# Layer two in three groups of 512 tokens, with the clip ahead of the exponential and other orders in the front

### Which function is being tuned?

```python
# attention, for every step t
m_new = np.maximum(f_gate + m, i_gate)
f_stab = np.exp(f_gate + m - m_new)
i_stab = np.exp(i_gate - m_new)
C = f_stab * C + i_stab * outer(v, k)
n = f_stab * n + i_stab * k
y = sigmoid(o_gate) * (C @ q) / max(abs(n . q), 1)
# layer one
h = x @ w_in
x = (h - np.tanh(h)) @ w_out
# layer two
h = x @ w_in
sp = np.where(h > 20.0, h, np.log1p(np.exp(np.minimum(h, 20.0))))
out = (h * np.tanh(sp)) @ w_out
```

### Which lines change?

Five things are changed. Layer two has three groups of 512 tokens, so that all twelve units have the form of units 4 to 11. The clip at 20 is taken on the hidden values, by VectorE from PSUM, and the exponential works in place on the clipped tile. The inputs of layer two are stored with their last 64 features doubled by ScalarE, and TensorE turns them from there, four blocks in the last group of layer one and the others ahead of the units. VectorE copies the first unit out once the low parts are made, not once the last sums of layer one are. In the front, the q and k rows are padded from 40 to 48, the loads of weights alternate otherwise, the order of scores, exponentials and splits is another, and two filler matmuls are left out.

```diff
-    POOL_UNITS = (0, 2, 3, 4, 5, 6, 7, 8, 9, 10, 11, 14, 15)
+    POOL_UNITS = (0, 1, 3, 4, 5, 6, 7, 8, 9, 10, 11, 14, 15)
+    IN_UNITS, OUT_UNITS = (0, 1, 3, 5), (2, 4, 6, 7)
...
+    def turned_in(j):
+        if j == 1:
+            return (4, 2), (5, 3)
+        return ((j + 4, 0),) if 1 < j < 8 else ()
...
         gate_loads(2, 0)
+        loads_qk(1, True)
         load_weights(sp, 2)
-        loads_qk(1, True)
         load_weights(sp, 3)
...
         def keep(g):
...
             for b in range(NB):
-                last = act_.activation(x2[:, bass.ds(2 * g + b, 1), :].rearrange("p a n -> p (a n)"), acc[b][:, 0:DM],
-                                       ACT.Copy)
+                to = x2[:, bass.ds(2 * g + b, 1), :].rearrange("p a n -> p (a n)")
+                act_.activation(to[:, 0:DM], acc[b][:, 0:DM], ACT.Copy).then_inc(act_link, 1)
+                last = act_.activation(to[:, DM:3 * P], acc[b][:, 2 * P:DM], ACT.Copy)
             last.then_inc(kept, 1)
...
         weights_from_rows(0, 1)
+        weights_from_rows(0, 2)
         weights_of(0, 0)
-        weights_from_rows(0, 2)
         weights_from_rows(0, 3)
...
         for b in range(NB):
+            x_high(y_turned, acc, b, b + 1, y_high)
             split_high(act_, 0, b)
-            x_high(y_turned, acc, b, b + 1, y_high)
...
-        def exps(j, first=False):
+        def exps(j):
             for p in range(PU):
-                act_.wait_ge(in2_done, PU * j + p + 1)
-                if not first:
-                    act_.wait_ge(prod2, PU * j + p + 1 - PU)
-                act_.activation(soft[:, p, :], hidden2[p][:, :], ACT.Exp).then_inc(exps2, 1)
+                act_.wait_ge(clipped2, PU * j + p + 1)
+                act_.activation(soft[:, p, :], soft[:, p, :], ACT.Exp).then_inc(exps2, 1)
...
             for p in range(PU):
-                act_.wait_ge(clipped2, PU * j + p + 1)
+                act_.wait_ge(exps2, PU * j + p + 1)
                 act_.activation(soft[:, p, :], soft[:, p, :], ACT.Ln, bias=1.0).then_inc(soft2, 1)
             if first:
                 keep(G - 1)
-            if block_ is not None:
-                wide_high(block_, hidden2[0])
+            for n, to in turned_in(j):
+                wide_high(n, hidden2[to])
...
         def clip(j, p, first):
             n = PU * j + p
             dve.wait_ge(in2_done, n + 1)
-            dve.wait_ge(exps2, n + 1)
+            if not first:
+                dve.wait_ge(prod2, n + 1 - PU)
+            dve.tensor_scalar(soft[:, p, :], hidden2[p][:, :], CAP, None, ALU.min).then_inc(clipped2, 1)
             if not first:
                 dve.wait_ge(low2, n + 1 - PU)
                 dve.tensor_copy(hid[:, p, :], hidden2[p][:, :]).then_inc(copied2, 1)
-            dve.tensor_scalar(soft[:, p, :], soft[:, p, :], EXP20, None, ALU.min).then_inc(clipped2, 1)
...
         clips(0, True)
-        dve.wait_ge(outs, RING + NP * G)
+        dve.wait_ge(highs, NP * G)
+        wait_low(dve, G - 1, NP - 2)
+        wait_low(dve, G - 1, NP - 1)
         for p in range(PU):
             copy_out(p)
...
         def first_group():
...
             residue(0, 1)
-            scan_gates(2, 0)
             residue(0, 2)
+            low_part(dve, 0, 1)
+            low_part(dve, 0, 2)
             weigh_scores(1, 2)
             weigh_scores(1, 3)
-            low_part(dve, 0, 1)
             mix(1, 0, False)
-            low_part(dve, 0, 2)
...
         pe.wait_ge(residues, H_BANKS + NP * G)
-        turn_x2(1)
-        in_of(0, 1)
+        in_wide(1)
         pe.wait_ge(kept, 1 + G)
-        out_unit(0, 0, 0, True)
-        in_of(1, 0)
...
-        for j in range(5, 8):
-            in_wide(j)
-            out_wide(j - 1, j)
-        for j in range(8, 11):
-            in_wide(j)
-            if j < 10:
-                out_wide(j - 1)
+        for j in range(1, 10):
+            out_wide(j - 1, turned_in(j))
+            in_wide(j + 1)
         in_wide(11)
         out_wide(9)
         out_wide(10)
```

More of the change, by code:

```diff
@@ L11 @@
 NEG = -1.0e30
-EXP20 = 485165195.40979
+CAP = 20.0
 def build(nc, q_t, k_t, k_tok, v_tok, o_tok, gate_i, gate_f, w_in1, w_out1, w_in2, w_out2, out):
-    CH, _, D, HP, L = q_t.shape
+    CH, _, DR, HP, L = q_t.shape
+    D = k_tok.shape[3]
     NH = 2 * HP
@@ L24, in build @@
     R = ODD + D
+    RR = ODD + DR
     QH = 4
@@ L134, in build @@
     assert 4 * PU * 2048 + WB * DM * 4 <= 2 * wo_size
[L135 to L140, removed]
+    tail = mix_at + 2 * wi_size
+    wide_hi = [place("wide0_hi", [P, 2, WB * L], F32R, tail),
+               place("wide1_hi", [P, 2, WB * L], F32R, act_at + RING * 2048)]
+    wide_lo = [place("wide0_lo", [P, 3, WB * L], F32R, front_at),
+               place("wide1_lo", [P, 3, WB * L], F32R, act_at + 2 * RING * 2048)]
+    masked = place("masked", [P, NB, L], F32R, tail + 2 * WB * L * 4)
+    assert tail + 2 * WB * L * 4 + NB * L * 4 <= nc.sbuf_usable_end
+    assert G == 6 and WB == PU and x_bytes == 3 * WB * L * 4 <= RING * 2048
     bank = [nc.alloc_psum_tensor(f"bank{n}", [P, 512], F32) for n in range(8)]
@@ L413, in _ @@
             load_weights(sp, n)
[L415 to L418, removed]
         def store_wide(w, i):
-            sp.dma_start(out[bass.ds((2 + 2 * w + i // NB) * L + i % NB * CH * L, L), :],
+            sp.dma_start(out[bass.ds((2 * w + i // NB) * L + i % NB * CH * L, L), :],
                          out_sb[:, i, :]).then_inc(stored, 16)
[L424 to L428, removed]
+        for w in range(2):
+            for i in range(WB):
+                sp.wait_ge(final_ready, WB * w + i + 1)
+                store_wide(w, i)
         for i in range(WB):
             sp.wait_ge(last_out[i], 1)
-            store_wide(1, i)
+            store_wide(2, i)
         sp.wait_ge(stored, 16 * NB * G)
@@ L508, in low_parts @@
                                    ALU.subtract).then_inc(low2, 1)
+        low_parts(0, 0)
+        low_parts(1, 1)
         split_low(pool, 14)
-        low_parts(0, 0)
+        low_parts(2, 0)
         split_low(pool, 15)
-        low_parts(1, 1)
-        with pool.Fori(1, G) as g:
+        low_parts(3, 1)
+        with pool.Fori(2, G) as g:
             low_parts(2 * g, 0)
@@ L553, in weights_of, with x_high, wide_high @@
             act_.activation(d, d, ACT.Exp).then_inc(weights, 1)
-        def x_high(turned, src, b, n, sem_out, to=x_hi):
+        def x_high(turned, src, b, n, sem_out):
             act_.wait_ge(turned, n)
-            act_.activation(to[:, 0:2, b * L:(b + 1) * L], src[b][:, 0:2 * P].rearrange("p (t n) -> p t n", t=2),
+            act_.activation(x_hi[:, 0:2, b * L:(b + 1) * L], src[b][:, 0:2 * P].rearrange("p (t n) -> p t n", t=2),
                             ACT.Copy).then_inc(act_link, 1)
-            act_.activation(to[:, 2, b * L:(b + 1) * L], src[b][:, 2 * P:3 * P], ACT.Copy,
+            act_.activation(x_hi[:, 2, b * L:(b + 1) * L], src[b][:, 2 * P:3 * P], ACT.Copy,
                             scale=low_half[:, 0:1]).then_inc(sem_out, 1)
+        def wide_high(n, src):
+            w, i = n // WB % 2, n % WB
+            cols_ = slice(i * L, (i + 1) * L)
+            act_.wait_ge(y2_turned, n + 1)
+            if n >= NB:
+                act_.wait_ge(x2_ready, n + 1 - NB)
+            act_.activation(wide_hi[w][:, :, cols_], src[:, 0:2 * P].rearrange("p (t n) -> p t n", t=2),
+                            ACT.Copy).then_inc(act_link, 1)
+            act_.activation(masked[:, n % NB, :], src[:, 2 * P:3 * P], ACT.Copy,
+                            scale=low_half[:, 0:1]).then_inc(y2_high, 1)
         def tanh(g, p):
@@ L640, in steps @@
                     next_high(c, 1)
-                if c is None and k == 5:
-                    for b in range(NB):
-                        x_high(y2_turned, score, b, b + 1, y2_high, early_hi)
+                if c is None and k in (4, 5):
+                    for turned in range(NB * (k - 4), NB * (k - 3)):
+                        wide_high(turned, first_turned[turned])
             if n is not None:
@@ L680, in _, with logs_and_tanhs @@
         steps(G - 1, None, None)
-        def x2_high(g):
-            for b in range(NB):
-                x_high(y2_turned, turn2, b, 2 * g + b + 1, y2_high)
-        def exps(j, first=False):
-            for p in range(PU):
-                if first and p == PU - 1:
-                    split_high(act_, 14)
-                act_.wait_ge(in2_done, PU * j + p + 1)
-                if not first:
-                    act_.wait_ge(prod2, PU * j + p + 1 - PU)
-                act_.activation(soft[:, p, :], hidden2[p][:, :], ACT.Exp).then_inc(exps2, 1)
[L696 to L706, removed]
+        def exps(j):
             for p in range(PU):
                 act_.wait_ge(clipped2, PU * j + p + 1)
+                act_.activation(soft[:, p, :], soft[:, p, :], ACT.Exp).then_inc(exps2, 1)
+        def logs_and_tanhs(j, first=False):
+            for p in range(PU):
```

(178 more changed lines are left out.)

123 lines of the change are left out of this document (45 added, 78 removed).

### Where does the old version spend its time?

One profiled execution on the slowest core, in us unless ns is written; L12 is line 12 of the kernel. 1 busy time (PEld: TensorE's weight loads), 2 busy tenths in 40 slices (PEclk: granted clock), 3 DMA queues, 4 the chain that ended last, 5 costly groups with the idle time before them and its releaser, 6 DMA issues.

```text
span 412.5 us, 10076 instructions
## 1 busy us (share of the span) xinstructions
PE 406.8 (99%) x3883; PEld 385.9 (94%) x3883; DVE 259.5 (63%) x534; ACT 278.0 (67%) x481; POOL 163.0 (40%) x130
## 2 busy tenths in 40 slices
PE   8998999999999999999999999999999999999997
PEld 5798999999999999999999999999989988998896
DVE  6687877695687759536366667866564465455460
ACT  5987557246426624622475798979779778887991
POOL 4478605223330422332078046550452254155243
PEclk9999999999999999999999999999999999999999
DMA  6994710440170049000422400000000000010001
GB/s 210 291 306 134 166 50 3 114 154 0 52 188 25 1 112 289 15 3 2 143 75 66 119 10 2 2 32 2 0 33 1 2 0 0 2 64 2 1 2 64
DMA packets 15827, 28.21 MB, mean 68 GB/s; under 512 B 2544, under 2 KB 8432, under 8 KB 15792
## 3 DMA queue, kind: packets, MB, share of 16 engines
q1 hardware_dynamic: 15404, 26.74, 21.9%
q10 hardware_dynamic: 388, 0.99, 0.7%
HBM read 25.73 MB, written 2.00 MB: 67 GB/s over the span
## 4 chain that ended last, share of the span: by engine, by line
PE 86%; ACT 6%; issue 3%; DVE 2%; POOL 1%; DMA 1%; ACTq 0%; DVEq 0%; POOLq 0%
PE bank L1240 41%; PE bank L1248 27%; PE bank L1493 10%; PE bank L1168 2%; PE bank L1183 2%; PE bank L1199 1%; ACT decay L546 1%; POOL act_lo L507 1%; PE bank L1209 1%; DMA qs<-q_t 1%; PE bank L1215 1%; PE bank L1469 1%; ACT soft L710 1%; ACT act_hi L725 0%; DVE top L807 0%
## 5 line engine op out<-in xcount | busy, mean ns | idle before, releaser
L507 POOL TENSOR_TENSOR act_lo<-hid,act_hi 128x512 fp32r<-128x512 f32 x48 | 66.0, 1407 | 96.4 <-ACT act_hi L725 96.4
L1240 PE MATMUL bank<-x_lo,wi_hi 128*128 128x256 f32 x330 | 88.6, 283 | 0.0
L1248 PE MATMUL bank<-wo_hi,act_hi 128*128 128x320 f32 x256 | 79.6, 311 | 1.0 <-DVE act_lo L231 1.0
L1248 PE MATMUL bank<-wo_hi,act_lo 128*128 128x320 f32 x256 | 79.1, 309 | 0.0
L1248 PE MATMUL bank<-wo_lo,act_hi 128*128 128x320 f32 x256 | 79.1, 309 | 0.0
L231 POOL TENSOR_TENSOR act_lo<-act,act_hi 128x512 fp32r<-128x512 f32 x28 | 36.2, 1293 | 102.7 <-ACT act_hi L573 102.7
L1240 PE MATMUL bank<-x_hi,wi_hi 128*128 128x256 f32 x220 | 64.5, 293 | 0.0
L1240 PEld LDWEIGHTS bank<-x_lo,wi_hi 128*128 128x128 f32 x330 | 63.1, 191 | 0.0
L1240 PE MATMUL bank<-x_hi,wi_lo 128*128 128x256 f32 x220 | 62.2, 283 | 0.0
L918 DVE TENSOR_TENSOR act<-bank,act 128x512 f32<-128x512 f32 x48 | 33.1, 690 | 44.0 <-ACT act L567 43.4
L567 ACT ACTIVATE act<-bank 128x512 f32<-128x512 f32 x48 | 28.7, 597 | 41.4 <-PE bank L1240 39.1
(11 more groups left out here) (154 smaller groups left out, 934.1 us busy)
## 6 DMA issues: line engine op xcount, KB each, us to landing
stage<-w_out SPq DMA_DIRECT2D x8, 640.0 KB, 4.6
decay<-neg_top_rows SPq DMA_DIRECT2D x8, 512.0 KB, 3.7
stage<-w_in SPq DMA_DIRECT2D x6, 512.0 KB, 6.9
ks<-k_t SPq DMA_DIRECT2D x12, 160.0 KB
kt<-k_tok SPq DMA_DIRECT2D x6, 320.0 KB, 6.9
out<-out_sb SPq DMA_DIRECT2D x12, 160.0 KB, 1.9
v<-v_tok SPq DMA_DIRECT2D x5, 328.0 KB, 6.3
qs<-q_t SPq DMA_DIRECT2D x10, 160.0 KB
```

Of the source, the lines that this page charges most:

```text
L507: pool.tensor_tensor(act2_lo[:, half, p, :], hid[:, p, :], act2_hi[:, half, p, :], ALU.subtract).then_inc(low2, 1)
L1240: last = pe.matmul(dst, w, x, start=(n == 0), stop=(n == len(parts) - 1))
L1248: last = pe.matmul(dst[b][:, 0:DM], a[:, t], w[:, j, :], start=(first and n == 0), stop=(last_tile and n == 2))
```

### How fast was the old version?

| | before |
|---|---|
| median of 3 runs | 415.99 us |
| the profiled execution's own time | 414.31 us |
| its span | 412.5 us |
| TensorE busy (PE) | 406.8 us, 99% |
| ScalarE busy (ACT) | 278.0 us, 67% |
| VectorE busy (DVE) | 259.5 us, 63% |
| GpSimd busy (POOL) | 163.0 us, 40% |
| chain that ended last: share of PE | 86% |
| granted TensorE clock, mean | 1.0 |

### What was predicted before the run?

The prediction took TensorE to bound the kernel nearly everywhere, busy 406.8 of 412.5 us. Gains of about 3.5 us less 2.7 in the tail left 0.8 us; it forecast 414.9 us, range 411.8 to 417.4.

### Faster or slower?

Run time went up by 1.7%.

The changed kernel takes 422.23 us (median of 4 runs, 421.52 to 422.81), the kernel before 415.17 us beside it: ratio 1.0172, 95% interval 1.0149 to 1.0194. The change costs 7.1 us. The profiled execution took 421.52 us, its span is 419.7 us, against 414.31 and 412.5 us. In some executions the first matmuls run at half pace, and some of the kernel before are longer by about as much; the ratios leave most of these out.

The account below looks back on a forecast made before the run.

Parts of the forecast that it names:

- 1.6 from wider projections: Layer two: four units change to the 512-token form, projecting in 7.28 us instead of 7.68, a gain of 1.6 us.
- 0.4 at the border of the layers: Between layers one and two: copying the first unit out earlier gains perhaps 0.4 us.
- 1.5 in the front: Start of the kernel: TensorE's 1.0 us wait goes, and gates and first turned block come about 0.5 us earlier.
- 2.7 us in the tail: Last two units: clips ahead of exponentials, in unit 11 behind copies waiting for GpSimd, start the tanhs some 2.7 us later.
- a wait of 1.0 us for a low part: Front: TensorE's one wait, 1.0 us, should go, since two low parts move up and the scan leaves.
- the first turned block 0.5 us earlier: Front: another exponential fills ScalarE's 0.64 us gap, bringing gates and first turned block about 0.5 us earlier.
- its strongest way to slower: Layer two: turned blocks sit behind their unit's clip, exponential and logarithm, with under 1 us to spare before the next projection.
- six misses: Layer two: six units miss the next projection by 0.5 us and the front gives nothing, giving about 418.5 us.
- its 2.0: Layer two and its border: the gains of 1.6 us from wider projections and 0.4 us from the earlier first copy.

### Why was the prediction wrong?

The prediction said 414.9 us, 411.8 to 417.4: gains of 3.5 us (1.6 from wider projections, 0.4 at the border of the layers, 1.5 in the front) less 2.7 us in the tail. From the 415.99 us of before that is 415.2, so its 414.9 is 0.3 under its own sum. Measured were 422.23 us, 7.1 us slower. **The main cause is two places where work was put behind a wait of another engine.** In the front, VectorE's split of a w_out unit stands ahead of the first residue of layer one and now starts and runs late; moving that one statement behind the first low part, with the clip order undone, took 3.5 us off the span (415.3 to a median of 411.8). In the tail, each clip of the last unit stands behind a copy that waits for GpSimd; putting the exponential ahead of the clip in all units took 4.4 us off (span 419.7 to 415.3), 3.9 of them behind the start of unit 10. With both the front and the clip order put back, the kernel took 0.9997 of the time before (0.9964 to 1.0029).

**The step that failed is the front.** The prediction had it gain 1.5 us: a wait of 1.0 us for a low part was to go, since two low parts move up and a scan leaves the first group, and another order of exponentials was to bring the first turned block 0.5 us earlier. It cost 3.5 us. The wait for the low part is still 0.7 us, and TensorE turns the first block at 13.90 us, 13.79 before. The new wait is one that the prediction's sum has no term for: it counted what left the first group, and not what now stands ahead of it. The scan now runs at 18.9 us, the split begins at 22.72 instead of 20.50 because ScalarE copies that unit's high part one place later, and it takes 3.75 us instead of 1.56 beside GpSimd's own split. TensorE waited 2.8 us for the residue behind it, and the scores of the third chunk began 3.5 us later (63.02 us, 59.50 before). The Trainium skill, SBUF — State Buffer, "Who interferes with whom", says that a VectorE instruction with two SBUF inputs contends with a GpSimd instruction that reads SBUF, for a pair of ports that is an exclusive lock. The trace agrees: a half of the split that takes 0.82 us alone took 2.42 us while GpSimd's (about 2 us each) ran.

**The tail's mechanism was right and its size too small.** The prediction had the last unit's chain 2.7 us later, because its clips stand behind copies that wait for GpSimd. From the start of unit 10 to the low part of unit 11 it was 27.2 us and became 30.0, so 2.85. But TensorE, then idle for 2.7 us, came back at a granted clock of 0.50, and its last 39 matmuls took 7.30 us instead of 6.00. The cost was 4.1 us, and the term for the clock was missing. The Trainium skill, TensorE: Matmul & The Clock Gate, "What's actually happening", puts it so: "the default state is throttled, and activity releases the throttle." The trace agrees with that in this tail: half clock after 2.7 us without a matmul, full clock again about 3 us into the sums. With the clips of the last unit taken ahead of its copies, TensorE waited 0.6 us, the clock stayed at full, and 3.7 of the 4.1 us came back.

**The 1.6 us of wider projections came only in part, and went again.** Three of the four changed units took 7.40 us or so and the fourth 7.66, not 7.28, and units 8 to 10 now take 7.40 too where they took 7.28. Up to unit 2 layer two was 1.0 us ahead. Then unit 3 waited 1.5 us for a turned block: this is what the prediction named as its strongest way to slower, blocks that sit behind the logarithms with under 1 us to spare. It missed once, not six times. (The 418.5 us that the prediction gave for six misses is not its own sum either: 414.9 with 1.5 for the front and six times 0.5 is 419.4.) From the start of layer two to unit 4 it was 57.8 us before and 58.0 after. With the front as before and the exponential ahead of the clip the trace has 341.3 us from the third chunk's scores to the last sums, 342.8 before. Of the 1.4 us between them 0.9 lie ahead of layer two, where the groups of layer one are a little shorter, which the prediction did not name; only the other 0.5 lie inside layer two and can be what is left of its 2.0. The interval of the times (0.9964 to 1.0029) is too wide to show them.

**What was not shown.** The late start of the split and its longer run beside GpSimd were not tried apart. Why the projections take 7.40 us in some units was not tried; units 4 to 7, at 7.28, read their turned inputs from one of two buffers, and all the others of the changed kernel from the other. That the padding of q and k rows costs time was not shown either: taken back alone it changed nothing (ratio 1.0155 against 1.0172), though in the padded kernel with the front's old order a wait of 1.7 us for q was followed by a half clock. Why the first matmuls run at half pace in some executions stays open too; with the split moved behind the low part and the exponential ahead of the clip it was four of eleven by their length.

### What carries over to other kernels?

When instructions are moved off one path, write down for the engine that gets them what now stands behind them, and whether another engine runs the same kind of instruction on the same memory at that moment: a split of 1.56 us became one of 3.75. In a chain of four engines on four tiles, do all of what the next engine needs before anything that waits for the slowest engine; the last unit has no other work to hide it. And price a new wait of TensorE of some us near the end with the clock that follows it.

### What did the runs show of the hardware?

- In the tail, around a wait of 2.7 us without a matmul, the granted clock was 0.92, 0.50 and 0.73 in stretches of 2 us from 406 us, and 1.00 from 412 us. With waits of 0.6 us in all in the same place it stayed at 1.00. In the front a wait of 2.8 us left the clock at 1.00 in the profiled execution of the changed kernel; the same 2.8 us was followed by 0.60 and 0.54 in that with the exponential ahead of the clip, and 2.2 us by 0.50 in that with unpadded rows.
- In the padded front with the old order, a wait of 1.7 us for q was followed by a granted clock of 0.50 for 8 us and more.
- In some executions the first matmuls ran at half pace (32 small sums in 1.94 us, 1.13 otherwise) while the rows show a granted clock of 1.00. With the split moved and the exponential ahead of the clip such an execution had a span of 418.8 us, and the others 411.3 to 412.3.
- Rows of q padded from 40 to 48 landed later: 4.71 to 5.25 us against 3.54 to 4.00 with 40. The DMA share of the stretch from 4 to 6 us was 1.03 to 1.06 with the padding and 0.67 to 0.74 without.
- A group of layer one took 35.8 us after the change and 36.1 before, with 16 matmuls of the first projection in 1.88 us instead of 1.92. Why was not tried.
